# Weight sums of a Strassen-like FFN kept in place: three pairs are written into the buffers of the gated products, and the second MoE tile prepares two pieces

## The edit

Three of the twelve pieces are written straight into the three buffers that the FFN reads, each where the FFN will look for it: piece 0 into `pairs[:, 1]`, piece 1 into `pairs[:, 2]`, piece 11 into `pairs[:, 0]` as before (`stays(n)`). They are still stored to memory, since blocks 1 and 2 of the FFN load them again. The two loads of pairs behind the tiles are gone, with PE's waits for them. Tile 1 is written out and has pieces 1 and 2; the loop runs over tiles 2 to 9 with piece j + 1; tile 10 has piece 11 alone. All stores now stand inside the tiles: those of pieces 0 and 1 at the end of tile 1's part on SP, that of piece 11 at the end of tile 10's.

```diff
+        def stays(n):
+            return isinstance(n, int) and piece_pair(n) < SLOTS
         def piece_home(n):
-            return pairs[:, 0] if isinstance(n, int) and n == GROUPS - 1 else staged
+            return pairs[:, piece_pair(n)] if stays(n) else staged
...
             whole_tile(0, (0,))
-            with eng.Fori(1, FULL - 2) as j:
-                whole_tile(j, (j,))
-            whole_tile(FULL - 2, (FULL - 2, FULL - 1))
+            whole_tile(1, (1, 2))
+            with eng.Fori(2, FULL - 2) as j:
+                whole_tile(j, (j + 1,))
+            whole_tile(FULL - 2, (FULL - 1,))
...
                 load(w2, j, 2 * j + 1)
-                if pieces and (not isinstance(j, int) or j):
-                    store_pair(j - 1)
+                if pieces and (not isinstance(j, int) or j > 1):
+                    store_pair(j)
                 load(w1, j + 1, 2 * j + 2)
                 for n in pieces:
                     wait(sp, fw_lo, n)
                     sp.dma_start(ffn_raw[:], ffn_w[bass.ds(n, 1)].rearrange("n p w -> (n p) w")).then_inc(fw_ld, 16)
+                if isinstance(j, int) and j == 1:
+                    for n in range(2):
+                        store_pair(n)
+                if isinstance(j, int) and j == FULL - 2:
+                    store_pair(FULL - 1)
...
-            for n in (FULL - 2, FULL - 1):
-                store_pair(n)
             sp.wait_ge(fw_st, 16 * GROUPS)
-            for u in range(1, SLOTS):
-                load_pair(u)
...
                 wait(act, fw_gain, n + 1)
-                if not isinstance(n, int) or n < GROUPS - 1:
+                if not stays(n):
                     wait(act, fw_st, 16 * n)
...
-                    wait(pe, pair_ld[slot], 16 * (u // SLOTS + (slot > 0)))
+                    wait(pe, pair_ld[slot], 16 * (u // SLOTS))
```

## What the kernel has to compute

```python
for t in range(S):                                   # 1. linear attention, S = 768, 4 batches x 8 heads of 48
    y[:, :, t] = einsum('bhd,bhde->bhe', rt, state + u*kt (x) vt)
    state = w * state + kt (x) vt
logits = x @ w_gate + modality_bias[modality_id]     # 2. MoE, 8 experts, one expert per token
e_idx = argmax(logits, axis=1)
h = maximum(x[mask] @ w1[e], 0.0)                    # 384 -> 1024
out[mask] = gate_w[mask, None] * (h @ w2[e])         # 1024 -> 384
xn = x / rms * rms_g                                 # 3. gated FFN
g = xn @ w_gate                                      # 384 -> 1536
return silu(g) * (xn @ w_val) @ w_out                # 1536 -> 384
```

## Baseline

| what | value |
|---|---|
| time, median of 3 runs | 831.32 us (831.23 to 832.3) |
| time of the profiled execution | 831.29 us |
| its span (first to last instruction) | 829.2 us |
| PE busy | 804.8 us (97%) |
| DVE, ACT, POOL busy | 498.1, 360.6, 146.6 us |
| chain that ended last: PE, DVE, issue, DMA | 87%, 6%, 4%, 2% |
| mean TensorE clock granted | 0.988 of full |

### Its profile

How to read it: one execution, slowest core, us unless ns; L and a number is a source line. 1 busy time by engine, 2 the same in 40 slices (tenths; PEclk the granted TensorE clock), 3 DMA queues, 4 the chain that set the end, 5 groups by cost and what they waited for, 6 DMA issues and landing times.

```text
span 829.2 us, 14892 instructions
## 1 busy us (share of the span) xinstructions
PE 804.8 (97%) x5145; PEld 727.8 (88%) x5145; DVE 498.1 (60%) x917; ACT 360.6 (43%) x859; POOL 146.6 (18%) x144
## 2 busy tenths in 40 slices
PE   7999997999999999989999999999999999999998
PEld 6888885899999999989789888988988898898888
DVE  6899998843337433414875287567528756732871
ACT  6788776544447544523432242234224223422420
POOL 5888561322212222010000000000000000000000
PEclk9999999999999999986999999999999999999999
DMA  8988742545455445290542144434213413421301
GB/s 240 272 255 260 251 166 75 190 151 181 171 192 218 149 164 178 85 346 6 203 174 81 64 144 184 134 136 169 86 63 139 189 58 137 161 93 59 132 10 68
DMA packets 35518, 125.01 MB, mean 151 GB/s; under 512 B 5234, under 2 KB 17806, under 8 KB 29440
## 3 DMA queue, kind: packets, MB, share of 16 engines
q1 hardware_dynamic: 30944, 114.32, 39.5%
q0 software_dynamic: 3328, 9.45, 3.9%
q10 hardware_dynamic: 1184, 0.45, 0.2%
HBM read 94.71 MB, written 30.29 MB: 151 GB/s over the span
## 4 chain that ended last, share of the span: by engine, by line
PE 87%; DVE 6%; issue 4%; DMA 2%; POOL 1%; ACT 1%; DVEq 0%; SPq 0%; POOLq 0%
PE bank L1702 44%; PE bank L1767 34%; PE bank L1583 2%; PE bank L1593 2%; DVE rkt L1039 2%; PE bank L1637 1%; DMA rkn_in<-rk_n 1%; PE bank L1632 1%; PE bank L1695 1%; PE bank L1619 1%; PE bank L1758 1%; DVE am L1156 1%; DVE am L1052 1%; DVE bonus L1046 0%; DVE state L1169 0%
## 5 line engine op out<-in xcount | busy, mean ns | idle before, releaser
L1767 PE MATMUL bank<-x_hi,pairs 128*128 128x512 f32 x792 | 249.6, 396 | 1.2 <-DVE second L1444 0.8
L1767 PEld LDWEIGHTS bank<-x_hi,pairs 128*128 128x128 f32 x792 | 147.8, 187 | 39.5 <-DVE second L1444 1.7
L1767 PE MATMUL bank<-x_lo,pairs 128*128 128x512 f32 x396 | 156.4, 395 | 0.0
L1343 DVE SCALAR_TENSOR_TENSOR h_lo<-bank,h_hi 128x512 fp32r<-128x512 f32 (+1 forms) x52 | 34.6, 669 | 114.0 <-ACT h_hi L874 81.7
L1702 PE MATMUL bank<-out_hi,hh 128*128 128x384 f32 x288 | 97.3, 338 | 0.0
L1702 PE MATMUL bank<-out_hi,hl 128*128 128x384 f32 x288 | 96.8, 336 | 0.0
L1702 PE MATMUL bank<-out_lo,hh 128*128 128x384 f32 x288 | 96.8, 336 | 0.0
L1702 PE MATMUL bank<-xg_hi,w_hi 128*128 128x256 f32 (+1 forms) x312 | 91.1, 292 | 3.8 <-issue 3.7
L1702 PE MATMUL bank<-xg_hi,w_lo 128*128 128x256 f32 (+1 forms) x312 | 91.1, 292 | 0.0
L1702 PE MATMUL bank<-xg_lo,w_hi 128*128 128x256 f32 (+1 forms) x312 | 91.0, 292 | 0.0
L1767 PEld LDWEIGHTS bank<-x_lo,pairs 128*128 128x128 f32 x396 | 74.2, 187 | 18.1
(11 more groups left out here) (240 smaller groups left out, 1387.6 us busy)
## 6 DMA issues: line engine op xcount, KB each, us to landing
pairs<-ffn_s SPq DMA_DIRECT2D x35, 1280.0 KB, 5.4
ffn_s<-staged SPq DMA_DIRECT2D x11, 1280.0 KB
rk_in<-rk_t SPq DMA_DIRECT2D x24, 448.0 KB, 4.4
rkn_in<-rk_n SPq DMA_DIRECT2D x24, 384.0 KB, 4.8
ffn_raw<-ffn_w SPq DMA_DIRECT2D x12, 576.0 KB
w_raw<-w SPq DMA_DIRECT2D x16, 384.0 KB, 4.2
y_in<-y_tok SPq DMA_DIRECT2D x3, 1540.0 KB, 8.1
v_in<-v_n SPq DMA_DIRECT2D x24, 192.0 KB, 4.0
```

The source lines that it names most:

```text
L1343: v.scalar_tensor_tensor(h_lo[:, hq, toks], ps_h[q][:, :, toks], 0.0, h_hi[:, hq, toks].bitcast(F32), ALU.max, ALU.subtract).then_inc(h_sp ...
L1767: last = pe.matmul(dst, pair[:, w, a, :], (x_hi, x_lo)[h][:, x, :], start=first and n == 0, stop=n == 2, skip_group_check=True)
```

## Measured

The kernel now needs 0.5% less time.

| kernel | median | runs | lowest to highest |
|---|---|---|---|
| before | 831.85 us | 20 | 828.1 to 835.64 |
| changed | 826.3 us | 20 | 823.78 to 834.14 |

The ratio is 0.995, 95% interval 0.9935 to 0.9966: faster by 0.5%, or 4.2 us, where the prediction won 9.2 (1.1%). The two medians lie 5.5 us apart; the means, 4.1 (831.5 and 827.4), since some of the changed kernel's executions are much longer than its median.

What follows compares the result with a forecast made beforehand. PE, 97% busy, was taken as the bound, losing time to a code-fetch hole and low clock before the FFN. The end wins 10.8 us, tile 2 costs 1.6: -9.2 from 831.29 gives 822.1 us, range 819.5 to 829.

Steps and rivals of the forecast that it cites:

- rule against it: PE's branch: DMA engines alternate queues packet by packet, so code waits 0.35 us, not 4; removing loads wins no branch time.
- rival of a fetch that is slow for its own sake: PE's branch over unused tiles: hole and low clock stay, tile 2's stall is added: 832.9 us, chance 0.13.
- (b): Lone tile: the clock stays up if the hole dropped it; `up` takes 8.0 us, `down` 4.2.
- rival of a clock that falls anyway: Lone tile: products of 128 columns, not the hole, drop the clock: 826 us, chance 0.11.
- (c): Before the FFN: DVE scales `y_in` 1.8 us behind PE; first gated product at 379.9 instead of 390.71, 10.8 us won.
- (a): End of the MoE: without two loads and two late stores there, PE idles 0.2 us instead of 3.7.
- (d): Two pieces in tile 1: ACT waits for two stores, so PE stands 1.6 us in tile 2; clock should bear it.
- its upper bound: Tile 2's stall: 3.4 us if the transfers run at half the rate at first.
- its rival at 825.6 us: Tile 2 stalls for 3.4 us and the clock falls there, 1.7 us more; chance 0.10.
- (e): Tile 10 with one piece: ACT waits for piece 11, tile 11's `down` still starts unhindered at 355.43; nothing won.
- (f): The three direct pieces and PE's missing waits cost and win nothing.

Runs made afterwards that it cites:

- 2: The changed kernel with the loads of pairs 1 and 2 put back behind the tiles, with PE's waits: 833.48 us, ratio 1.0009.
- 5: The kernel before with the lone tile's first 72 products 256 columns wide instead of 128: 825.99 us, ratio 0.993.
- 7: The kernel before with piece 0 written straight into pair 1's buffer and pair 2 loaded back in tile 10, late stores kept: 828.18 us, ratio 0.9937.
- 1: The changed kernel without ACT's wait for stores ahead of piece 2: 820.36 us, ratio 0.9883.
- 6: The changed kernel again, unaltered, for a second profile (the repeat): 825.44 us, ratio 0.9954.
- 8: The changed kernel without ACT's wait for stores ahead of piece 2, measured again: 821.76 us, ratio 0.9892.
- 3: The changed kernel with the lone tile's `up` products 256 columns wide instead of 128: 826.6 us, ratio 0.9948.

## Looking back

### Why the prediction was right in its direction and off in its size

```profile
q8 instruction: 1, 0.02, 12.3%
q8 instruction: 1, 0.02, 5.7%
```

It moves in 1.0 to 1.15 us with and without data beside it, and from its end to the end of the branch are 1.4 to 1.5 us. It starts 2.6 us into the branch in 2, 3.9 in 5 and 3.0 in 7. So all of the difference is waiting ahead of this one piece.

The prediction's rule against it took one packet of the profile, 0.35 us, for what the Trainium skill (DMA: Bandwidth & Descriptors, Queues, rings and completion order) calls a packet. By that page of the Trainium skill a packet is typically some 9 to 17 descriptors. If a packet of the profile is one descriptor, which no run here shows, the rule allows an estimated 9 x 0.35 = 3.1 us or more beside pairs, and the branch was 2.9 us slower there. Beside `y_in`, whose packets in the profile take about 0.07 us, 17 of them would be an estimated 1.2 us, and the branch was 1.5 and 2.0 us slower (2, 7). So the rule is neither shown nor refuted here; only its reading as one wait of 0.35 us fell.

The rival of a fetch that is slow for its own sake fell with this: in 2 the code is the changed kernel's but for the two loads.

**(b) The clock in the lone tile: right in most executions, not in all.** With no long hole the 96 products took 12.5 us in the profiles of 1, 6 and 8, against 12.2 forecast. In the first profile of the changed kernel they took 18.9, after the same hole. So the rival of a clock that falls anyway was not wrong: it is a matter of the single execution. Whether the narrow products, the short hole or both bring it down is not shown. The four slowest of the repeat lie some 8 us above its main group, more than the 5.3 us that the low clock cost from tile 11's end to the first gated product (22.5 us in the first profile, 17.2 in the repeat's; of the products' 6.5 us a part hides behind DVE). The rest would have to be tile 2 and the layers ahead. That the lone tile is behind each slow execution is inferred, since only one such execution of the changed kernel has a trace.

**(c) DVE is late next: right.** In 1 and 6 the turns wait for DVE's scaling and take 3.9 us with their waits (375.56 to 379.42), against 3.7 forecast. Together (a), (b) and (c) won 9.7 and 9.8 us, where 10.8 were forecast; the missing 1.1 are 0.7 of hole, 0.3 in the products and 0.1 in the turns.

**(d) Two pieces in tile 1: the step that failed,** by its size. The forecast gave PE 1.6 us of standing, "The clock should bear 1.6 us". Measured were 3.1 us in the first profile and 3.2 in the repeat, and the clock fell behind it both times, for 3.1 and 1.8 us more. That is 5.0 to 6.2 us for a term of 1.6, where the prediction had put the clock's part at nothing. Of the error in the stall, all lies in one sum: from DVE's end (183.05) the stores took until 193.86, 10.8 us, where 9.0 were worked out. From there to the end of the first `h_lo` it is 4.3 us, as forecast. Two things made the 1.8 us. The sum had let the raw piece move at the stores' rate, in 1.5 us, but the stores' first packet starts 2.6 us behind the raw piece's first (186.6 and 184.0), which is 1.1 us. And it took 6.66 us from the issue of the second store in the kernel before, where the first had been moving for 0.65 us already (its first packet is at 351.3). The windows (columns as in the earlier trace rows):

```profile
184.00:186.00 2.00, 2.00 (x14) 2.00 (x13) 0.00 (x0) 0.00 (x0) 0.00 (x0) 1.00 0.93 145
186.00:188.00 2.00, 2.00 (x19) 2.00 (x18) 0.00 (x0) 0.25 (x1) 0.00 (x0) 1.00 1.03 406
```

In its first 2 us the engines are 93% busy at 145 GB/s, a third of what they move later; the same load alone, in the kernel before in tile 1, took 2.0 us from its first packet to its last, here 3.4. Why it is slower with two stores queued behind it was not tested. The prediction had this as its upper bound (half the rate at first, 3.4 us) and as its rival at 825.6 us, with a chance of 0.10. That rival is what happened: the changed kernel's medians are 826.3 and 825.4. Experiment 1 takes exactly this term away and gives 820.4 and 821.8, where the forecast without it would have been 822.1 - 1.6 = 820.5. That agreement is in part luck: at the end only 9.7 us were won and not 10.8, and the begin of the MoE moves by up to 3 us from one profile to another.

**(e) and (f): right.** Tile 10 and tile 11 run unhindered (8.34 us of `down` in all profiles). From the first gated product to the end are 438.5 us in the profile of before and 438.4 in that of the changed kernel.

The book for the repeat's profile: before 829.2 of span; tile 2 +3.2 + 1.8; the end -9.8; the MoE's start some 1.4 earlier (359.02 - 355.43 = 3.6 where tile 2 alone gives 5.0). That makes 823.0; the span is 822.8.

**What stays open.** What decides whether the clock falls in the lone tile after a hole of 0.8 us; whether wide products alone (3) gain anything on the mean, as they win 5.6 us in the kernel before (5); and why 2 of the 7 executions of 7 took 821.6 us, 7 less than the rest, with a mean clock of 0.995.

**The better version.** The change without the needless wait: 820.36 and 821.76 us, 1.1 to 1.2% faster than before. With wide products in the lone tile too it is 821.64, not distinguishable in its median, with the narrowest spread.

### What to carry to other kernels

Ahead of a far jump, leave the DMA engines empty: in this kernel PE's branch over seven tiles of code costs 3.6 to 3.8 us in quiet and 5 to 6.5 beside full transfers, and each large transfer that was tried counts, not only the one under suspicion. A transfer taken away can also matter by what it pushed back. When work moves into an earlier place, look which waits move with it and whether they still guard anything: here a wait that guarded a buffer in which nothing lay yet ate 3.7 to 5.9 of 10 to 11 us. Price a stall of PE with the clock it may take along, and price a load by what its own kind moved, not by the rate of its neighbours, with a margin where others queue behind it.

### What the hardware showed that was not expected

- **The same code, two times.** The changed kernel's executions lie 10 us apart with the mean granted clock from 0.981 to 1.0, those of experiment 1 6.5 us.
- **One piece of code waits.** All that data adds to PE's branch lies ahead of a single transfer of 16 KB, which itself takes 1.0 to 1.15 us either way.
- **Width brings the clock back.** In the kernel before, behind a hole of 3.5 to 3.7 us, 96 products took 14.5 us with `up` 256 columns wide and 20.5 with `up` 128 wide, although the first make more columns.
- **A hole isn't all.** Behind holes of 0.8 to 0.9 us the lone tile's clock stayed up in the profiles of 1, 6 and 8 and fell, some 2 to 3 us into the products, in the first profile of the changed kernel. Behind waits of 3.0 to 3.2 us in tile 2 it fell in all four profiles that have them (two of the changed kernel, 2 and 3), with products 384 wide right behind it, and came back within the 120 products.
- **Engines differ in the same jump.** In the changed kernel's first profile PE took 3.65 us, SP 3.2, ACT 2.6 and DVE 0.7. In that of the kernel before DVE took 3.1 us (358.0 to 361.1), beside the loads of pairs.
